# Attention scores as plain fp32 matmuls, and a new PSUM layout for outputs and sides

**Profiler page.** How to read it: one execution, slowest core, us unless ns; L and a number is a source line. 1 busy time by engine, 2 the same in 40 slices (tenths; PEclk the granted TensorE clock), 3 DMA queues, 4 the chain that set the end, 5 groups by cost and what they waited for, 6 DMA issues and landing times.

```text
span 613.6 us, 11380 instructions
## 1 busy us (share of the span) xinstructions
PE 595.6 (97%) x4192; PEld 534.7 (87%) x4192; DVE 414.2 (68%) x815; ACT 275.9 (45%) x591; POOL 207.2 (34%) x213
## 2 busy tenths in 40 slices
PE   5999888999999999999999999999999999999997
PEld 4888777988989899999989898989999898989896
DVE  4879877768998545575455887789845557554533
ACT  6778765464644323243232774646432225232322
POOL 7699852578960000000000698796000000000000
PEclk9999989999999999999999999999999999999999
DMA  7624162286895544545354366869556536366501
GB/s 259 218 81 116 66 255 79 95 283 235 297 386 198 178 184 156 204 141 219 129 227 157 123 232 263 277 238 331 212 210 204 226 129 230 122 210 217 198 41 69
DMA packets 16152, 118.05 MB, mean 192 GB/s; under 512 B 1840, under 2 KB 2160, under 8 KB 9968
## 3 DMA queue, kind: packets, MB, share of 16 engines
q1 hardware_dynamic: 16112, 117.55, 53.2%
HBM read 85.03 MB, written 32.51 MB: 192 GB/s over the span
## 4 chain that ended last, share of the span: by engine, by line
PE 83%; DVE 6%; POOL 4%; issue 4%; ACT 2%; DMA 1%; DVEq 0%; SPq 0%; ACTq 0%; POOLq 0%
PE psum L1038 12%; PE psum L1040 12%; PE psum L1039 12%; PE psum L1081 7%; PE psum L1080 7%; PE psum L1082 7%; PE psum L1075 6%; PE psum L1076 6%; PE psum L1077 6%; PE psum L966 2%; PE psum L1009 2%; PE psum L979 2%; POOL up_split L544 2%; POOL low L522 1%; DVE gated L913 1%
## 5 line engine op out<-in xcount | busy, mean ns | idle before, releaser
L1038 PE MATMUL psum<-x_split,up_split 128*128 128x256 f32 x672 | 190.9, 284 | 0.5 <-POOL up_split L544 0.4
L1040 PE MATMUL psum<-x_split,up_split 128*128 128x256 f32 x672 | 190.1, 283 | 0.0
L1039 PE MATMUL psum<-x_split,up_split 128*128 128x256 f32 x672 | 190.1, 283 | 0.0
L1038 PEld LDWEIGHTS psum<-x_split,up_split 128*128 128x128 f32 x672 | 128.7, 192 | 4.9 <-POOL up_split L544 2.8
L1039 PEld LDWEIGHTS psum<-x_split,up_split 128*128 128x128 f32 x672 | 128.8, 192 | 1.6
L1040 PEld LDWEIGHTS psum<-x_split,up_split 128*128 128x128 f32 x672 | 128.7, 192 | 0.0
L544 POOL TENSOR_TENSOR up_split<-up_raw,up_split 128x512 fp32r<-128x512 f32 (+1 forms) x32 | 38.6, 1224 | 191.1 <-ACT up_split L638 191.1
L895 DVE TENSOR_TENSOR hidden<-psum,hidden 128x512 f32<-128x512 f32 x48 | 32.9, 686 | 77.7 <-PE psum L1040 77.7
L700 ACT ACTIVATE gated<-hidden,one_half 128x512 f32<-128x512 f32 x48 | 32.4, 716 | 100.1 <-DVE hidden L906 100.1
L1075 PE MATMUL psum<-gated_split,down_split 128*128 128x512 f32 x192 | 75.0, 391 | 0.0
L1080 PE MATMUL psum<-down_split,gated_split 128*128 128x512 f32 x192 | 75.0, 391 | 0.0
(11 more groups left out here) (87 smaller groups left out, 988.6 us busy)
## 6 DMA issues: line engine op xcount, KB each, us to landing
up_split<-kept_up SPq DMA_DIRECT2D x32, 1792.0 KB, 7.3
kept_up<-up_split SPq DMA_DIRECT2D x16, 1792.0 KB, 6.7
up_raw<-w SPq DMA_DIRECT2D x16, 512.0 KB, 8.5
down_raw<-w SPq DMA_DIRECT2D x16, 512.0 KB, 9.2
raw<-qk SPq DMA_DIRECT2D x7, 776.0 KB, 4.6
values<-v_keys SPq DMA_DIRECT2D x8, 384.0 KB
out<-y_stage SPq DMA_DIRECT2D x12, 256.0 KB, 8.6
raw<-qk SPq DMA_DIRECT2D x1, 264.0 KB, 3.3
```

What stands on the lines that cost most here:

```text
L1038: pe.matmul(product_at(q), w_high, x_high, start=d == 0, stop=False)
L1039: pe.matmul(product_at(q), w_high, x_low, start=False, stop=False)
L1040: last = pe.matmul(product_at(q), w_low, x_high, start=False, stop=d == 1)
```

**Old kernel.**

| what | before |
|---|---|
| median of three runs | 614.54 us (614.3 to 614.57) |
| span of the profiled execution | 613.6 us |
| TensorE busy | 595.6 us (97%) |
| VectorE busy | 414.2 us (68%) |
| ScalarE busy | 275.9 us (45%) |
| GpSimd busy | 207.2 us (34%) |
| 20 to 80 us: TensorE / VectorE / ScalarE / GpSimd busy | 56.4 / 51.7 / 45.2 / 51.6 us |
| granted TensorE clock, 0 to 80 / 80 to 100 / after 100 us | 1.00 / 0.91 / 1.00 |

**Computes.**

```python
scores = scale * np.matmul(q, k.transpose(0, 1, 3, 2))
keep = is_sink | in_window            # key < 4, or 0 <= query - key < 128
scores = np.where(keep, scores, -1e9)
a = np.exp(scores - scores.max(-1, keepdims=True))
a = a / (a.sum(-1, keepdims=True) + 1e-9)
attn_out = np.matmul(a, v)            # then heads are laid side by side: x (1536, 512)
h = x @ w_in;  x = (h * np.clip(h + 3, 0, 6) / 6) @ w_out
h = x @ w_in2; out = (h / (1 + np.exp(-1.702 * h))) @ w_out2
```

**Modification.**

- Scores are one plain fp32 matmul for each head and step, of q and k as loaded. The split buffers and all splitting of q and k go away on GpSimd, ScalarE and VectorE. A buffer of loaded q and k is now free for the next load when its scores are computed, no longer when it is split.
- The key columns are laid out anew, so that an even step has its sinks behind its two key blocks and the odd step after it ahead of them. In the ring of probabilities the sink columns of both steps are adjacent, and one transpose takes both.
- The outputs of both steps lie in bank 6 of PSUM and the sides in bank 7; before, banks 6 and 7 each held one step's output and sides. The wait for the normalised output (x_copied) moves from the side transposes to the values product. The sides are 3 x 128 columns a round; they were 4 x 128.
- The sink values are loaded twice, into separate rows of two slots, the rest zero.

```diff
+def paired_plan(n_blocks, sinks):
+
+    segs, starts, columns, at = [], [], [], {}
+    for block in range(n_blocks):
+        if block < 2:
+            segs.append([(b * P, P, b * P) for b in range(block + 1)])
+            starts.append(0)
+        elif block % 2 == 0:
+            segs.append([((block - 1) * P, P, 0), (block * P, P, P), (0, sinks, 2 * P)])
+            starts.append(at[block - 1])
+        else:
+            segs.append([((block - 1) * P, P, sinks), (block * P, P, P + sinks), (0, sinks, 0)])
+            starts.append(at[block - 1] - sinks)
+        if block and block % 2:
+            if block > 1:
+                columns += list(range((block - 1) * P, block * P))
+            at[block] = len(columns)
+            columns += list(range(block * P, (block + 1) * P))
+        elif block:
+            columns += list(range(block * P, (block + 1) * P)) + list(range(sinks))
+            at[block] = len(columns)
+        else:
+            columns += list(range(P))
+    return segs, starts, columns
...
-        high = [attn(f"high{b}", [P, QK], F32R) for b in range(2)]
-        low = [attn(f"low{b}", [P, QK], F32R) for b in range(2)]
         values = [attn(f"values{b}", [P, NB, P], F32) for b in range(2)]
-        sink_values = [attn(f"sink_values{b}", [P, P], F32) for b in range(2)]
+        sink_values = [attn(f"sink_values{b}", [P, 2, P], F32) for b in range(2)]
         masks = attn("masks", [P, len(MASK_AT), WMAX], F32)
         identity = place("identity", [P, P], F32, at_identity)
         probs = attn("probs", [P, PROBS_RING, WMAX, 2], F32)
         probs_T = attn("probs_T", [P, 4, 2, 2 * P], F32)
-        sides = attn("sides", [P, 2, 2, 2 * P], F32)
+        sides = attn("sides", [P, 2, 3 * P], F32)
         neg_max = attn("neg_max", [P, PROBS_RING, 2], F32)
         total = attn("total", [P, PROBS_RING, 2], F32)
         unused = attn("unused", [P, 2], F32)
         denominator = attn("denominator", [P, 2, 2, 2], F32)
         inverse = place("inverse", [P, 2, 2, P], F32, at_inverse)
 
-        def keys(split, b, h, lo, hi):
-            return split[b][h * DH:(h + 1) * DH, lo:hi]
-
-        def queries(split, b, h, i):
-            return split[b][h * DH:(h + 1) * DH, KC + i * P:KC + (i + 1) * P]
+        def keys(b, h, i):
+            return raw[b][h * DH:(h + 1) * DH, KEY_START[i]:KEY_START[i] + WIDTH[i]]
+
+        def queries(b, h, i):
+            return raw[b][h * DH:(h + 1) * DH, KC + i * P:KC + (i + 1) * P]
...
-        def sides_at(k, lo, hi):
-            return psum[:, 6 + k % 2, P + lo:P + hi]
-
-        def out_at(k):
-            return psum[:, 6 + k % 2, 0:P]
-
-        def both_sides(lo):
-            return psum[:, 6:8, P + lo:3 * P]
+        def out_at(k, h):
+            return psum[h * DH:(h + 1) * DH, 6, k % 2 * P:(k % 2 + 1) * P]
 
         def both_outs():
-            return psum[:, 6:8, 0:P]
+            return psum[:, 6, 0:2 * P]
+
+        def sides_at(lo, hi):
+            return psum[:, 7, lo:hi]
+
+        def both_sink_probs(k):
+            at = (ring(k) * WMAX + 2 * P) * 2
+            return probs[:, :, :, :].rearrange("p r w h -> p (r w h)")[:, at:at + 4 * SINKS]
...
-                if due(4 * n - 6):
-                    sp.wait_ge(qk_split, 4 * n - 6)
-                if isinstance(n, int) and n == 2:
-                    sp.wait_ge(first_split, 2)
+                if due(n - 1):
+                    sp.wait_ge(scores_ready, 2 * NB * (n - 1))
...
-            for i, (at, end) in enumerate(((FIRST, KC), (KC + FIRST, QK))):
-                pool.wait_ge(rest_rounded, i + 1)
-                pool.tensor_tensor(low[0][:, at:end], raw[0][:, at:end], high[0][:, at:end].bitcast(F32), ALU.subtract
-                                   ).then_inc(qk_split, 1)
...
-            def split_next_pair(it, k):
-                b, i = PAIR(k), BLOCK(k)
-                n = 2 * it + b
-                if i == 5 or (isinstance(n, int) and n == 2 * HEAD_PAIRS - 1):
-                    return
-                if i == 0:
-                    pool.wait_ge(raw_loaded[1 - b], 16 * it + 16)
-                    if due(n):
-                        pool.wait_ge(scores_ready, 2 * NB * n)
-                    pool.sem_inc(round_begun, 1)
-                    pool.tensor_copy(high[1 - b][:, :], raw[1 - b][:, :]).then_inc(qk_rounded, 1)
-                else:
-                    part = slice((i - 1) * (QK // 4), i * (QK // 4))
-                    pool.wait_ge(qk_rounded, n + 1)
-                    pool.tensor_tensor(low[1 - b][:, part], raw[1 - b][:, part], high[1 - b][:, part].bitcast(F32),
-                                       ALU.subtract).then_inc(qk_split, 1)
...
-            for i, at in enumerate((0, KC)):
-                act.wait_ge(first_loaded[i], 16)
-                act.activation(high[0][:, at:at + FIRST], raw[0][:, at:at + FIRST], ACT.Copy).then_inc(first_rounded, 1)
-            for i, (at, end) in enumerate(((FIRST, KC), (KC + FIRST, QK))):
-                act.wait_ge(rest_loaded[i], 16)
-                act.activation(high[0][:, at:end], raw[0][:, at:end], ACT.Copy).then_inc(rest_rounded, 1)
...
-                act.activation(sides[:, 1, :, at:2 * P], both_sides(at), ACT.Copy).then_inc(sides_copied[1], 1)
+                act.activation(sides[:, 1, at:3 * P], sides_at(at, 3 * P), ACT.Copy).then_inc(sides_copied[1], 1)
...
-                in_first = isinstance(it, int) and it == 0 and k < NB
-                if in_first and i == 0:
-                    pe.wait_ge(first_split, 2)
-                if i == (2 if in_first else 0):
-                    pe.wait_ge(qk_split, 4 * (2 * it + k // NB) + 2)
+                if isinstance(it, int) and it == 0 and k < NB:
+                    if i == 0:
+                        pe.wait_ge(first_loaded[0], 16)
+                        pe.wait_ge(first_loaded[1], 16)
+                    elif i == 2:
+                        pe.wait_ge(rest_loaded[0], 16)
+                        pe.wait_ge(rest_loaded[1], 16)
+                elif i == 0:
+                    pe.wait_ge(raw_loaded[b], 16 * (it + b))
                 free = 2 * (steps(it, k) - 1)
                 if due(free):
                     pe.wait_ge(masked, free)
-                terms = ((high, high), (high, low), (low, high))
-                for first, n_keys, column in RUNS[i]:
-                    for t, (q_part, k_part) in enumerate(terms):
-                        for h in range(2):
-                            last = pe.matmul(scores_at(k, h, column, column + n_keys), queries(q_part, b, h, i),
-                                             keys(k_part, b, h, first, first + n_keys), start=t == 0, stop=t == 2)
-                            if t == 2:
-                                last.then_inc(scores_ready, 1)
+                for h in range(2):
+                    pe.matmul(scores_at(k, h, 0, WIDTH[i]), queries(b, h, i), keys(b, h, i), start=True, stop=True
+                              ).then_inc(scores_ready, 1)
...
             def side_transposes(it, k):
                 g = groups(it, k)
                 if isinstance(it, int) and g == 0:
-                    pe.wait_ge(sides_cleared, 2)
+                    pe.wait_ge(sides_cleared, 1)
                 pe.wait_ge(widened, g + 1)
                 if due(g):
-                    pe.wait_ge(x_copied, g)
-                for j in (k, k + 1):
-                    if CUT[BLOCK(j)]:
-                        pe.transpose(psum[0:2 * SINKS, 6 + j % 2, P:2 * P],
-                                     probs[:, ring(j), P:P + SINKS, :].rearrange("p s h -> p (s h)"), identity[:, :])
-                    last = pe.transpose(sides_at(j, P, 2 * P), inverse[:, group_slot(k), j % 2, :], identity[:, :])
+                    pe.wait_ge(sides_copied[1 - group_slot(k)], it * (BODY // 4) + (k - 2) // 4 + 1)
+                if CUT[BLOCK(k)]:
+                    pe.transpose(psum[0:4 * SINKS, 7, 0:P], both_sink_probs(k), identity[:, :])
+                for j in range(2):
+                    last = pe.transpose(sides_at((1 + j) * P, (2 + j) * P), inverse[:, group_slot(k), j, :], identity[:, :])
                 last.then_inc(sides_ready, 1)
 
             def values_product(it, k):
                 b, g, slot = PAIR(k), groups(it, k), group_slot(k)
                 if k % 2 == 0:
                     pe.wait_ge(sides_copied[slot], it * (BODY // 4) + k // 4 + 1)
+                    if due(g):
+                        pe.wait_ge(x_copied, g)
                 pe.wait_ge(T_copied[k % 2], g + 1)
                 i = BLOCK(k)
                 if i == 0:
-                    pe.wait_ge(v_loaded[b], 32 * (it + k // BODY) + 32)
-                parts = [(values[b][:, first // P, :], probs_T[:, k % 4, :, j * P:(j + 1) * P])
-                         for j, (first, _, _) in enumerate(WHOLE[i])]
-                for j, (value, prob) in enumerate(parts):
+                    pe.wait_ge(v_loaded[b], 48 * (it + k // BODY) + 48)
```

(62 more changed lines are left out.)

**Effect.** The edit saved 1.2% of the run time.

The changed kernel takes 606.26 us (606.16 to 607.62, 4 runs) beside 614.42 us of the kernel before: 8.2 us less by the medians, a ratio of 0.9875, 95% interval 0.9853 to 0.9897. Timed a second time it took 607.31 us beside 613.86 us: 0.9885, interval 0.986 to 0.991.

What follows compares the result with a forecast made beforehand. No engine alone was taken to bound attention; TensorE and VectorE were near level, with a chain of waits through GpSimd. Scores +8, transposes -1.8, waits -7 and start -2.3 made -3 us: 611.5 us, range 606.5 to 617.

Steps and rivals of the forecast that it cites:

- the price of the plain scores: Attention, scores on TensorE: plain fp32 costs 0.35 us more a round, times 24 and 0.91 for narrow steps, 8 us.
- the forecast's own sum: Attention stage: 8 for scores, less 1.8 for side transposes, 7 for waits and 2.3 for the start, -3 us.
- Waits of some 7 us: TensorE in attention: of about 10 us of waits on GpSimd and VectorE replaced, 7 counted as won.
- the wait for the normalised output: TensorE before the side transposes, 4.6 us: moves behind scores, sides and transposes, so most of it vanishes.
- The start: Start of attention: scores no longer wait for the splitting; 2 us earlier in the text, 2.3 in the sum.
- two heads' fp32 matmuls overlap on their halves of the rows: Scores on TensorE: overlap assumed; without it a round costs 1.8 us, 25 us more in all, about 627 us.
- The feed-forward stages: The stages after attention: they stay as they are.
- about 10 us of waits on GpSimd and VectorE together: TensorE in attention: its own work grows by 6 us and replaces about 10 us of these waits.
- a chain of waits that runs through GpSimd for 19 us: Attention: the chain runs some 19 us through GpSimd, whose splitting of q and k takes 29.3 us for low parts alone.

**Why the gain was larger than forecast.**

**The main cause.** TensorE no longer stops, ahead of transposes that don't need it, for the normalised output that VectorE finishes late in the last rounds. With banks of their own for outputs and sides and this wait moved to the values product, and with scores still split, the kernel was 3.1 us faster (610.98 us beside 613.8). Put back ahead of the side transposes in the changed kernel, the wait alone cost 2.5 to 3.1 us (610.09 us beside 613.8). The other parts are smaller. Plain scores without any splitting gave 2.3 us on their own (611.81 us beside 613.8), about what they win at the start: the second round of scores begins at 5.83 us in that kernel and not at 8.26. The shared transpose of two steps' sinks gave 0.9 to 1.8 us. The three sum to 6.3 to 7.2 us, where the whole change gave 7.1 in the second timing (0.9885 of 613.86) and 8.2 in the first.

In the profiles, attention ends 7.7 us earlier: 2.0 us are the start (6.27 us in place of 8.26), and the rest of the stage, 93.74 us before and 88.03 after, is 5.7 us shorter. TensorE's own work in it grew by about 0.7 us (2.5 for the scores, as worked out below, less 1.8 for sixteen transposes), so 6.4 us of waits and of lower clock went.

**The step that failed: the price of the plain scores.** The forecast put 8 us on them: 0.35 us more in each of 24 rounds of two steps, from 0.70 us for twelve split matmuls to between 0.9 and 1.1 for four plain ones. The 0.70 was six pairs times the distance of their starts, and left out what a round of scores costs at its ends; the 1.1 had it in. TensorE in the kernel before, a whole round of scores and the transpose behind it:

```profile
51.74 0.39 PE L966 MATMUL psum<-high 64*128 64x260 f32 x2
51.96 0.29 PE L966 MATMUL psum<-low,high 64*128 64x260 f32 x2
52.08 0.28 PE L966 MATMUL psum<-high,low 64*128 64x260 f32 x2
...
52.66 0.27 PE L992 MATMUL psum<-identity,probs 128*8 128x128 f32 x1
```

And in the kernel after:

```profile
50.00 1.15 PE L950 MATMUL psum<-raw 64*128 64x260 f32 x8
51.08 0.28 PE L973 MATMUL psum<-identity,probs 128*16 128x128 f32 x1
```

Before the change only the middle pairs start 0.12 us apart; after the first pair it is 0.22, and behind the last 0.21. From the first score to the next transpose it is 0.92 us before (0.88 to 0.93 in all rounds without a wait) and 1.08 us after. Two rounds of three pay 0.17 us more, the third (blocks 0 and 1) 0.02 us less. That makes 16 x 0.17 - 8 x 0.02 = 2.5 us, not 8. With it the forecast's own sum (scores, less transposes, waits and start) is 2.5 - 1.8 - 7 - 2.3 = -8.6 us, beside a measured -8.2.

After the change, four passes for each of two steps, both heads at once, are eight at 0.108 us (260 columns at 2.4 GHz, the clock granted there), or 0.87 us, and 0.21 us at the ends make the 1.08. The Trainium skill says the same of the passes: "FP8 and Floating Point Precision", in its precision notes on TensorE, gives true fp32 four passes through the array. The trace agrees, by two records a matmul and 1.08 us. Four passes stand in place of three products, so by that page alone the array would work a third longer, an estimate. The round as a whole grew by 17%: its ends cost about 0.2 us in both, and a pass of both heads takes 0.11 us where a product of both heads took 0.12.

**What was right.** Waits of some 7 us were counted as won, and 6.4 went by the profiles, up to 1.4 of them the clock's. The forecast named the wait for the normalised output, 4.6 us ahead of the side transposes, and said that most of it would vanish; it did. The start was to come 2.3 us earlier and came 2.0. That two heads' fp32 matmuls overlap on their halves of the rows held too; had they not, a round would have taken 1.8 us by the forecast's estimate, and it took 1.08. The feed-forward stages were to stay as they are, and take 511.5 us against 511.6.

**What was right by number and loose by place.** The forecast counted about 10 us of waits on GpSimd and VectorE together, without saying in which rounds, and set beside it a chain of waits that runs through GpSimd for 19 us. But the thirteen rounds behind the start gained nothing (47.14 us before, 47.42 after). With plain scores alone, which free GpSimd of the same work, they took 47.52 us: about 1.0 us of waits went, and the longer scores took 1.4. A chain through GpSimd was no brake worth its length. The gain came from the last six rounds, where VectorE's extra work for x made the normalised output late: 5.0 of the 7.7 us in the profiles, up to 1.4 of them the clock's.

**What stays open.** The profiled execution of the kernel before does not seem to be a typical one. Behind its 1.5 us pause the clock falls, and its mean granted clock is 0.997. Of 29 other executions of that kernel for which the clock was recorded, three have 0.997; they took 615.65 to 616.45 us, 1.8 to 2.7 us more than the medians of 613.86 and 613.8. (Two others were as slow, 615.64 and 616.03 us, at 1.00.) The profiled span, 613.6 us, is 1.7 us above the median span of the 29, 611.9. So the profile makes the rounds behind 84 us of the kernel before too long, by up to that; with plain scores alone the rounds 18 to 22 took 18.26 us and not 19.70. The moved wait shows 3.5 us in these rounds by the profiles (16.23 us), and is worth 3.1 us in all by the timing. The whole of 7.7 us in the profiles stands even so beside 7.1 and 8.2 timed, as the profiled execution of the changed kernel, 607.62 us, was the slowest of its four too. Why the clock falls in some executions and not in others is not known: with plain scores alone there is a pause of 1.57 us at 81.7 us, in the changed kernel with the wait put back one of 1.52 us, and the clock stays at 1.00 in both. Nor is known what a busy GpSimd that waits for nothing costs the kernel.

**What to carry to other kernels.**

Price an instruction sequence by the distance from its first start to the first start of what follows it, on both sides of the comparison; the distance between middle instructions leaves out the ends, here 0.21 us of 0.92. Put a wait ahead of the first instruction that needs it, and no earlier: the price shows only in the rounds in which the other engine is late. Here the two tiles got banks of their own with it; whether the wait could have moved without that was not tried. When a resource looks busy on the chain of waits, compare round lengths with and without it before counting the chain's length as a gain.

**What the runs showed of the hardware.**

In the profiled execution of the kernel before, the granted clock fell to the 1.2 GHz level at about 85.6 us, right behind a pause of TensorE of 1.5 us, and was back at 2.4 GHz at about 89.0 us; eight transposes took 1.71 us in place of 0.95. In two other kernels a pause of 1.52 and one of 1.57 us were followed by no fall.

VectorE's operations between two SBUF tiles took up to three and a half times as long when GpSimd was at work (128x256: 0.42 us alone, up to 1.49 so). Timeline of VectorE and GpSimd, kernel before:

```profile
70.33 1.24 POOL L553 CAST up_split<-up_sums 128x1024 fp32r<-128x1024 f32 x1
...
70.59 1.25 DVE L818 TENSOR_TENSOR x_sums<-x_all,x_sums 128x256 f32<-128x256 f32 x1
...
74.90 0.42 DVE L818 TENSOR_TENSOR x_sums<-x_all,x_sums 128x256 f32<-128x256 f32 x1
74.97 1.23 POOL L522 TENSOR_TENSOR low<-raw,high 128x388 fp32r<-128x388 f32 x1
75.24 1.25 DVE L824 TENSOR_TENSOR x_split<-x_all,x_split 128x256 fp32r<-128x256 f32 x1
```

The same form takes 1.25 us when it starts behind GpSimd's and 0.42 when it starts ahead. The slow ones end 0.27 and 0.29 us after GpSimd's operation ends, as if they waited for it and then ran. (Their run is 0.42 us long alone; times on GpSimd are rough.) The Trainium skill, "SBUF — State Buffer", section "SBUF: two separate sides", calls the ports that the two engines share an exclusive lock held for a whole instruction, which fits these rows. The sum of the sixteen such operations for x on VectorE in attention is 12.9 us before and 11.8 after, so the relief of GpSimd gave VectorE about 1 us here and no more, as GpSimd's work on the weights still collides with them. The 1.49 us of low parts at 83.55 us, behind which the normalised output came late, stand beside such work of 1.49 us on GpSimd from 83.26 us on. Alone they would take 0.42, so by an estimate from these rows some 1.1 us of the pause of 1.49 us came from there.
